# Six small reorderings of the instruction streams in a fused attention, token mixing and channel mixing kernel

### What does this kernel compute?

```python
def _attn_ref(q, k, v, n_global, n_local):       # B,H,S,D = 2,8,768,64
    scores = scale * np.matmul(q, k.transpose(0, 1, 3, 2))
...
    keep = is_global | is_local                  # 8 global keys, the last 96 keys
    dist = np.where(is_global & ~is_local, float(n_local), np.abs(rel).astype(np.float32))
...
    scores = scores + bias[None, :, :, :]
    scores = np.where(keep, scores, -1000000000.0)
...
    return np.matmul(a, v).astype(np.float32)

def _moe_ref(x, w_tok1, w_tok2, w_ch1, w_ch2):   # 768->256->768 tokens, 512->1536->512 channels
    xt = x.transpose(0, 2, 1)
    h = np.maximum(xt @ w_tok1, 0.0) @ w_tok2
    u = x + h.transpose(0, 2, 1)
    h2 = np.maximum(u @ w_ch1, 0.0) @ w_ch2
    return (u + h2).astype(np.float32)

def _moe2_ref(x, w_theta, w_tok_r, w_tok_i, w_ch):
    theta = x @ w_theta
    cos_t, sin_t = (np.cos(theta), np.sin(theta))
    zr = x * cos_t
    zi = x * sin_t
    yr = np.einsum('ts,bsd->btd', w_tok_r, zr)
    yi = np.einsum('ts,bsd->btd', w_tok_i, zi)
    y = yr + yi
    u = x + y
    return (u + np.maximum(u @ w_ch, 0.0)).astype(np.float32)
```

### What was edited?

Nothing of the arithmetic changes; instructions change place within the streams of ScalarE (`act`), VectorE (`dve`) and TensorE (`pe`). (1) ScalarE's copy of the first product of pair 1 to `p1` comes behind the last two sums' high parts, not ahead of them. (2) The tiles of the next stage are split behind pair 4 and not behind pair 2, on ScalarE and VectorE. (3) VectorE joins the global bias ahead of a unit's first scores, no longer behind the last scores of the unit before, and in the first unit the second half moves from step 1 to step 2. (4) VectorE takes the last four accumulators in one go and then splits the tile. (5) TensorE makes `angles(2)` in the middle of `mix(0)`, not ahead of it.

```diff
--- before.py
+++ after.py
@@ -929,27 +929,20 @@
                     act.activation(r1_at(b * PAIR_F, f, 0, c * SC, SC), bank[6 + i % 2][:, 0:SC],
                                    ACT.Relu).then_inc(r1_hi, 1)
 
-                def copy_first(i):
-                    m = b * JOINS + i - 1
-                    act.wait_ge(r1_ready, products_by(b, i - 1) + 1)
-                    if m:
-                        act.wait_ge(u_taken, 3 * m - 2)
-                    act.activation(p1, bank[6][:, 0:SC], ACT.Copy).then_inc(p1_copied, 1)
-
                 result_to_hi(0)
                 for i in range(len(REGULAR)):
                     if i + 1 < len(REGULAR):
                         result_to_hi(i + 1)
-                    else:
-                        copy_first(1)
                     sum_to_hi(2 * i)
                     sum_to_hi(2 * i + 1)
 
                 for i in range(1, PAIR_F):
                     n, m = b * PAIR_F + i, b * JOINS + i - 1
                     done = products_by(b, i - 1)
-                    if i > 1:
-                        copy_first(i)
+                    act.wait_ge(r1_ready, done + 1)
+                    if m:
+                        act.wait_ge(u_taken, 3 * m - 2)
+                    act.activation(p1, bank[6][:, 0:SC], ACT.Copy).then_inc(p1_copied, 1)
                     last = b == B - 1 and i == PAIR_F - 1
                     if last:
                         sines(0)
@@ -968,7 +961,7 @@
                     act.activation(r1_at(n, 1, 0, 0, SC), bank[6][:, 0:SC], ACT.Relu).then_inc(r1_hi, 1)
                     act.wait_ge(c_sum, 2 * m + 2)
                     act.activation(r1_at(n, 0, 0, SC, SC), bank[7][:, 0:SC], ACT.Relu).then_inc(r1_hi, 1)
-                    if i == PAIR_F - 4:
+                    if i == PAIR_F - 2:
                         for t in range(3 if b + 1 < B else 2):
                             tile_to_hi((b + 1) * T + t)
                     if last:
@@ -1124,18 +1117,28 @@
                 n, p = divmod(m, PAIRS)
                 if m == 4 * PAIRS + 2:
                     flag = load_flag(dve)
+                if n == 0 and p % 2 == 0:
+                    dve.wait_ge(gbias_ready, 1)
+                    dve.wait_ge(own_ready, p // 2 + 1)
+                    join_globals(slice(2 * p, 2 * p + HALF_H))
                 if m == 0:
-                    dve.wait_ge(gbias_ready, 1)
-                    dve.wait_ge(own_ready, 1)
-                    join_globals(slice(0, HALF_H))
                     first_queries_lo(1)
                     keys_lo(0, 1)
                 if m == 1:
                     dve.wait_ge(bias_ready, H)
                 if m == PAIRS:
+                    dve.wait_ge(gbias_ready, 2)
                     dve.wait_ge(prev_ready, 2)
                 if m == PAIRS + 1:
                     dve.wait_ge(prev_ready, H)
+                if n and p == 0 and n % T < 3:
+                    dve.wait_ge(ttr_done, 2 * m)
+                    if n % T == 0:
+                        join_globals(slice(0, H))
+                    else:
+                        if n % T == 1:
+                            dve.tensor_copy(bias[:, :, OWN:OWN + G], own_bias[:, :, :])
+                        link(dve.tensor_copy(bias[:, :, P:OWN], gbias[:, :, n % T, :]))
                 first = UNSEEN if n % T else OWN
                 for e in range(2):
                     h = 2 * p + e
@@ -1148,21 +1151,9 @@
                                              op0=ALU.add, op1=ALU.min,
                                              accum_out=nmax[:, n % 2, h:h + 1]).then_inc(ttr_done, 1)
                 if m == 1:
-                    dve.wait_ge(own_ready, 2)
-                    join_globals(slice(HALF_H, H))
                     find_base(slice(UNSEEN, P))
                 if m == PAIRS - 1:
                     build_global_bias(1, 2)
-                    dve.wait_ge(gbias_ready, 2)
-                after = n + 1
-                if p == PAIRS - 1 and after < UNITS and after % T < 3:
-                    dve.wait_ge(ttr_done, 2 * m + 2)
-                    if after % T == 0:
-                        join_globals(slice(0, H))
-                    else:
-                        if after % T == 1:
-                            dve.tensor_copy(bias[:, :, OWN:OWN + G], own_bias[:, :, :])
-                        link(dve.tensor_copy(bias[:, :, P:OWN], gbias[:, :, after % T, :]))
                 q = (m - 5) // 2 if m >= 5 and m % 2 else None
                 if q is not None:
                     read_sums(q)
@@ -1270,11 +1261,9 @@
                     take_h2(b - 1, 2)
                     take_h2(b - 1, 3)
                     tile_to_lo(b * T + 4)
-                    take_h2(b - 1, 4)
-                    take_h2(b - 1, 5)
+                    for i in range(4, 2 * KD):
+                        take_h2(b - 1, i)
                     tile_to_lo(b * T + 5)
-                    take_h2(b - 1, 6)
-                    take_h2(b - 1, 7)
                     finish_x2(b - 1, 0)
                     finish_x2(b - 1, 1)
                 for j in range(KJ):
@@ -1783,7 +1772,7 @@
                         for d in range(KD):
                             mm = other_tokens(d)
                     mm.then_inc(z_used, 1)
-                    if b == 0 and i == 0 and 0 < s < T - 2:
+                    if b == 0 and i == 0 and s + 2 < T:
                         angles(g + 2)
 
             def last_channels(b, i):
@@ -1820,8 +1809,6 @@
             for b in range(B):
                 for s in range(T):
                     g = b * T + s
-                    if g == 0:
-                        angles(2)
                     if b and 1 <= s < T - 1:
                         angles(g + 1)
                     mix(g)
```

### Where does the old version spend its time?

How to read it: one execution, slowest core, us unless ns; L and a number is a source line. 1 busy time by engine, 2 the same in 40 slices (tenths; PEclk the granted TensorE clock), 3 DMA queues, 4 the chain that set the end, 5 groups by cost and what they waited for, 6 DMA issues and landing times.

```text
span 496.0 us, 8394 instructions
## 1 busy us (share of the span) xinstructions
PE 487.6 (98%) x2917; PEld 445.6 (90%) x2917; DVE 325.8 (66%) x797; ACT 192.3 (39%) x413; POOL 267.7 (54%) x315
## 2 busy tenths in 40 slices
PE   7999999999999999999999999999989999999997
PEld 5999999899999999889999998888878899888897
DVE  7998999569535433399625436798887665655552
ACT  6999898555112121146112214344232321321230
POOL 3575566599798983739798882554930310000040
PEclk9999999999999999999999999999989999999999
DMA  7897675522132232104242242133102211000002
GB/s 239 326 304 242 239 219 147 157 85 84 58 95 85 83 110 85 44 0 128 64 129 85 72 134 72 65 110 125 42 2 60 67 66 64 0 1 0 2 32 96
DMA packets 27083, 49.81 MB, mean 100 GB/s; under 512 B 3360, under 2 KB 17696, under 8 KB 27040
## 3 DMA queue, kind: packets, MB, share of 16 engines
q1 hardware_dynamic: 27040, 49.26, 31.6%
HBM read 39.81 MB, written 3.15 MB: 87 GB/s over the span
## 4 chain that ended last, share of the span: by engine, by line
PE 87%; DVE 11%; issue 1%; ACT 1%; DMA 1%; DVEq 0%
PE bank L323 63%; PE bank L1800 7%; PE bank L1506 5%; PE bank L1536 4%; PE bank L1539 4%; PE bank L1520 2%; PE bank L1518 2%; DVE act_raw L1224 2%; DVE zc L1240 1%; DVE zs L1258 1%; DVE act_raw L1218 1%; DVE za L1234 1%; DVE tile L1202 1%; DVE zb L1253 1%; DMA counts<-both_counts 1%
## 5 line engine op out<-in xcount | busy, mean ns | idle before, releaser
L323 PE MATMUL bank<-wsplit 128*128 128x256 f32 (+2 forms) x816 | 148.8, 338 | 0.0
L323 PEld LDWEIGHTS bank<-wsplit 128*128 128x128 f32 x816 | 134.1, 188 | 13.3
L710 POOL TENSOR_TENSOR wsplit<-wraw,wsplit 128x512 fp32r<-128x512 f32 (+1 forms) x77 | 102.1, 1327 | 41.4 <-ACT wsplit L883 25.5
L323 PE MATMUL bank<-wsplit,zs 128*128 128x512 f32 (+1 forms) x576 | 105.0, 342 | 2.1 <-DVE zs L1258 2.1
L323 PEld LDWEIGHTS bank<-wsplit,zs 128*128 128x128 f32 x576 | 90.9, 191 | 16.7 <-issue 2.5
L778 POOL TENSOR_TENSOR split<-act_raw,split 128x384 fp32r<-128x384 f32 x12 | 12.5, 1079 | 105.5 <-ACT split L1008 105.5
L652 POOL TENSOR_TENSOR wsplit<-qk_raw,wsplit 64x256 fp32r<-64x256 f32 x46 | 38.0, 827 | 33.1 <-DVE wsplit L1051 32.8
L323 PE MATMUL bank<-split,wsplit 128*128 128x384 f32 x276 | 53.8, 339 | 0.4 <-DVE zb L1235 0.3
L704 POOL CAST wsplit<-wraw 128x512 fp32r<-128x512 f32 (+1 forms) x59 | 36.1, 612 | 26.9 <-PE bank L323 17.5
L323 PEld LDWEIGHTS bank<-split,wsplit 128*128 128x128 f32 x276 | 47.3, 188 | 1.1 <-DVE zb L1235 0.5
L1371 DVE SCALAR_TENSOR_TENSOR wsplit<-bank,wsplit 128x384 fp32r<-128x384 f32 x30 | 16.7, 558 | 38.1 <-ACT wsplit L961 26.9
(11 more groups left out here) (126 smaller groups left out, 749.9 us busy)
## 6 DMA issues: line engine op xcount, KB each, us to landing
wraw<-weights SPq DMA_DIRECT2D x28, 512.0 KB, 3.4
qk_raw<-qk SPq DMA_DIRECT2D x23, 528.0 KB, 4.5
wraw<-weights SPq DMA_DIRECT2D x8, 768.0 KB, 4.1
vt<-v SPq DMA_DIRECT2D x10, 520.0 KB, 4.6
xT<-turned SPq DMA_DIRECT2D x64, 48.0 KB, 2.0
out<-act_raw SPq DMA_DIRECT2D x16, 192.0 KB, 1.9
xT<-turned_early SPq DMA_DIRECT2D x16, 96.0 KB, 2.7
xT<-wraw SPq DMA_DIRECT2D x32, 48.0 KB, 2.0
```

The source lines that it names most:

```text
L323: mm = pe.matmul(dst, lhs(a), rhs(c), start=first and i == 0, stop=last and i == 2, skip_group_check=True)
L710: ins = pool.tensor_tensor(dst[:, cols], src[:, cols], hi[:, cols].bitcast(F32), ALU.subtract)
```

### What were the times without the change?

| what | before |
| --- | --- |
| time, median of 3 runs | 497.62 us (497.48 to 497.82) |
| the profiled execution's own time | 497.82 us |
| its span in the profile | 496.0 us |
| granted TensorE clock, mean | 0.996 |
| PE (TensorE matmul) busy | 487.6 us, 98% |
| DVE (VectorE) busy | 325.8 us, 66% |
| POOL (GpSimd) busy | 267.7 us, 54% |
| ACT (ScalarE) busy | 192.3 us, 39% |

### Did it help?

Run time went up by 1.2%.

The changed kernel takes 503.17 us (median of 6 runs, 501.53 to 504.45); the kernel before, on the same chip and beside it, takes 496.81 us (6 runs, 495.94 to 497.82). The ratio by all the runs is 1.0122, with a 95% interval of 1.0097 to 1.0148; the two medians are 6.4 us apart. The profiled execution of the changed kernel took 501.59 us, and its mean granted clock was 1.000; that of before took 497.82 us at 0.996, so the two spans, 499.8 and 496.0 us, are not like for like. The fifth experiment shows where that clock fell.

What follows compares the result with a forecast made beforehand. The prediction took TensorE, busy 98% of the span, to bound the kernel. Its terms, 3.7 + 0.8 + 0.75 + 0.5 + 0.2 = 6.0 us slower, gave 503.6 us, with a range of 501.2 to 505.4 us.

Steps and rivals of the forecast that it cites:

- That TensorE bounds the kernel and a move costs what TensorE waits: Whole kernel: TensorE busy 98% of the span; a move costs its added wait and regains only from existing waits.
- The late copy: Copy to p1, both batches: ends at about 236.15, TensorE waits about 1.85 us each, 3.7 us in all, nothing absorbs it.
- The late `angles(2)`: Ahead of mix(0): TensorE idles 2.8 us, 2.1 us comes out of the wait on VectorE's sines; net 0.8 us.
- The tiles split two pairs later: Behind pair 4: 0.45 us at angles(0), and some 0.3 us in the first batch, where ScalarE's tiles delay the next copy.
- The last four accumulators taken ahead of the last tile: Last tile: two takes of 0.75 us ahead push it past the matmul that needs it, by 0.5 us.
- The joins of the bias ahead of the scores: Attention: joining the bias later gives VectorE the same work with less slack, 0 to 0.4 us.
- The sum: All moves together: 3.7 + 0.8 + 0.75 + 0.5 + 0.2 = 6.0 us slower, so 503.6 us.
- the two things that were to make the change free: Copy in time, VectorE's adds (325 to 361 us) undisturbed, freeing 2.1 us: about 496.5 us; chance of faster 0.02, same 0.02.

Runs made afterwards that it cites:

- The fifth experiment: Kernel before plus eight unread 512-column matmuls ahead of TensorE's 2.11 us wait in mix(3): 496.23 us against 496.41 us, ratio 0.9998.

### Why was the prediction right?

The forecast was 503.6 us and slower; 503.17 us was measured, 1.0122 times the kernel before (1.0097 to 1.0148). The main cause is that ScalarE's copy of the first product of pair 1 to `p1` stands behind the last two high parts of the sums: TensorE waits 1.63 and 1.62 us for it in the two batches. With that move alone the kernel is 3.7 us slower at the full granted clock. With that move alone undone, the span of the whole change falls from 499.8 us to 496.0 us in one of the two executions at that clock (the other had 498.3 us, and what it lost is not known), and from 501.3 to 497.4 us by the medians of the executions at a clock of 0.996 or 0.997.

Point by point:

- That TensorE bounds the kernel and a move costs what TensorE waits: right. Its busy time was 487.6 us and is 486.3 us, and its listed waits rose from 5.1 to 10.0 us; 0.8 us of that rise lies at the start of the attention and cost nothing, since the matmul behind it starts at the same time.
- The late copy, forecast at 3.7 us because it would end 1.85 us after TensorE wants its product, twice: 3.7 us by itself, with waits of 1.63 and 1.62 us. The mechanism was right. The copy's operand was there, and it is the order of ScalarE's stream that holds it up: ScalarE idled 1.10 us ahead of a high part whose sum VectorE had not finished. With the copy between the two high parts TensorE waited 1.15 us and not 1.62 us. Nothing later absorbed it, as forecast: with the copy alone moved, the later wait for the sines was 2.16 us, and 2.11 us before, because the sines are fed by TensorE and were later by as much.
- The late `angles(2)`, forecast at 0.8 us net, an idle time of 2.8 us less the 2.1 us of the wait on the sines: 0.4 us by itself. The exchange was right, a wait of 2.55 us ahead of `mix(0)` for the vanished 2.11 us. The size was off: the difference of the forecast's own two numbers is 0.7 and not 0.8 us, and its 2.8 us run from the start of `angles(2)` to the start of what follows it, where the wait that came is 2.55 us. 2.55 - 2.11 = 0.44 us.
- The tiles split two pairs later, forecast at 0.45 us in the second batch (its own times give 294.96 + 0.6 - 295.17 = 0.39 us) and 0.3 us in the first: 0.6 us at `angles(0)`, of which 0.25 us came back at the next product, where the kernel before waits 0.33 us for VectorE and the changed one doesn't; and nothing in the first batch. There ScalarE ended its three tiles at 184.79 and then idled 0.50 us for the product that it copies next, so the tiles held up nothing.
- The last four accumulators taken ahead of the last tile, forecast at 0.5 us: 0.56 us.
- The joins of the bias ahead of the scores, forecast at 0 to 0.4 us: 0.45 us. The missed part is that one of VectorE's copies, 0.18 us long before, took 0.71 us in its new place beside a subtraction of GpSimd, and the first scores of the second unit wait behind it. These last three moves together cost 1.5 us in a run of their own; their shares are read from the traces.
- The sum: at the full clock the whole change costs 5.4 us, and the parts 3.7, 0.4 and 1.5 us; 6.0 us were forecast. The terms other than the copy were 2.25 us in the forecast and 1.9 us in the runs. The closeness of 503.6 to 503.17 is partly luck: 6.0 us were added to 497.62 us, a median of executions that by their times (497.48 to 497.82 us) had each lost 1.5 us to a lower clock. The medians are 6.4 us apart because four of the six timed executions of the changed kernel had a clock of 0.997 or less, and of the six before three lay in the upper of its two groups, which is enough to move its median by half of that step.
- Neither of the two things that were to make the change free happened. The copy did not come in time, and VectorE's additions at the start of the last block, stretched beside GpSimd, were as long as before: 1.78 us for one of 128x512 before and after, where one of the same size takes 0.69 us some 15 us later.

That the slower time is a matter of the clock is ruled out: the profiled execution of the changed kernel had a mean clock of 1.000 and was still 5.4 us over the span of the kernel before at that clock. Whether the change also makes the drops more frequent is open; six executions don't tell.

### What carries over to other kernels?

In a stream that is executed in order, an operation whose operand is ready still makes its consumer wait for everything that stands ahead of it, and above all for the waits of what stands ahead. Put the one that a saturated engine needs next first, and read from the timeline when its operand was ready, not how long it takes. A filler moved out of one wait and into another is worth only the difference of the two waits; follow both before pricing it. Moving short work to another place can also put it beside another engine's work, where the same copy took four times as long here.

### What did the runs show of the hardware?

TensorE's granted clock fell to 0.50 (1.2 GHz of 2.4) at single waits of 2.1 to 2.6 us, in the midst of a kernel in which TensorE is busy 98% of the time: 24 matmuls behind the wait took 5.98 to 6.00 us where they take 4.40 to 4.50 us otherwise. It shows in four of the profiles (at waits of 2.11, 2.16, 2.54 and 2.55 us) and not at waits of 2.13, 2.16 and 2.56 us in three others, so the length of the wait alone does not decide it. It goes with the executions: of 22 of the kernel before, 13 lay at 496.07 to 496.54 us and nine at 497.57 to 497.95 us. With its wait of 2.11 us filled by eight matmuls that nobody reads, none of 12 lay in the upper group (two lay above it, and what they lost is not known). So a wait costs more on average than its length, and kernels with such waits are best compared by executions at the same clock. Why the clock falls in some executions and not in others is open. The Trainium skill, on the page "TensorE: Matmul & The Clock Gate", under "What's actually happening", says that the gate has only two levels, half and full, and that the same kernel sees another pattern from run to run; this trace agrees, with 0.50 at the lowest, 1.00 otherwise, and two groups of times 1.5 us apart.

VectorE's copy of 64 bfloat16 values per partition took 0.18 us alone, in all five profiles with the old place of the copy, and 0.71 us in all three with the new one. In that of the whole change it stands beside a GpSimd subtraction that ran from 14.29 to 15.09 us. The Trainium skill, on the page "SBUF — State Buffer", under "SBUF: two separate sides", says that the two engines share a pair of ports; an instruction of VectorE that needs it is blocked for as long as one of GpSimd holds it, which is to its end. This trace agrees: the copy started at 14.41 and ended at 15.12 us, just after the subtraction.
